# The first four attention tiles of a fused three-layer kernel: r and k turned on TensorE instead of loaded twice, and outputs written straight in x's layout

**Trace summary.** How to read it: one execution, slowest core, us unless ns; L and a number is a source line. 1 busy time by engine, 2 the same in 40 slices (tenths; PEclk the granted TensorE clock), 3 DMA queues, 4 the chain that set the end, 5 groups by cost and what they waited for, 6 DMA issues and landing times.

```text
span 672.3 us, 14837 instructions
## 1 busy us (share of the span) xinstructions
PE 667.3 (99%) x5577; PEld 567.1 (84%) x5577; DVE 433.3 (64%) x764; ACT 279.5 (42%) x448; POOL 195.1 (29%) x179
## 2 busy tenths in 40 slices
PE   9999999999999999999999999999999999999998
PEld 6887888888888888888888888888899999999998
DVE  7599784544545444545545443577788888888873
ACT  3654434232432324232422334444455554555552
POOL 7754433143303440333304101000122333333310
PEclk9999999999999999999999999999999999999999
DMA  8735651233204430323223120130244444444431
GB/s 213 226 104 154 184 145 39 73 95 84 83 0 116 115 88 8 82 82 96 69 54 101 37 87 1 37 89 32 70 164 144 164 148 148 157 153 153 153 127 47
DMA packets 46345, 69.25 MB, mean 103 GB/s; under 512 B 4961, under 2 KB 35170, under 8 KB 46306
## 3 DMA queue, kind: packets, MB, share of 16 engines
q1 hardware_dynamic: 44448, 63.99, 31.2%
q10 hardware_dynamic: 1858, 4.72, 2.4%
HBM read 48.50 MB, written 20.19 MB: 102 GB/s over the span
## 4 chain that ended last, share of the span: by engine, by line
PE 97%; DVE 2%; issue 1%; ACT 0%; POOL 0%; DVEq 0%; POOLq 0%
PE ps L1055 18%; PE ps L1057 17%; PE ps L1056 17%; PE ps L1231 15%; PE ps L1275 10%; PE ps L1281 5%; PE ps L1062 2%; PE ps L1050 2%; PE ps L1047 2%; PE ps L1046 2%; PE ps L1091 1%; PE ps L1145 1%; PE ps L1152 1%; PE ps L1080 1%; PE ps L1114 1%; PE ps L1070 1%
## 5 line engine op out<-in xcount | busy, mean ns | idle before, releaser
L883 DVE SCALAR_TENSOR_TENSOR ps<-ps,relus 128x512 f32<-128x512 f32 x96 | 67.0, 698 | 171.8 <-ACT relus L637 171.7
L637 ACT ACTIVATE relus<-ps 128x512 f32<-128x512 f32 x96 | 57.4, 598 | 238.6 <-PE ps L1057 233.0
L491 POOL TENSOR_TENSOR rkT<-rkT,decay 112x512 f32<-112x512 f32 x40 | 52.6, 1337 | 223.9 <-DMA rkT<-rk 217.2
L1055 PE MATMUL ps<-xT_hi,win_hi 128*128 128x512 f32 x270 | 105.0, 389 | 0.0
L1056 PE MATMUL ps<-xT_lo,win_hi 128*128 128x512 f32 x270 | 105.0, 389 | 0.0
L1057 PE MATMUL ps<-xT_hi,win_lo 128*128 128x512 f32 x270 | 105.0, 389 | 0.0
L1055 PE MATMUL ps<-g_hi,wout_hi 128*128 128x512 f32 x252 | 100.5, 399 | 0.0
L1057 PE MATMUL ps<-g_hi,wout_lo 128*128 128x512 f32 x252 | 98.2, 390 | 0.0
L1056 PE MATMUL ps<-g_lo,wout_hi 128*128 128x512 f32 x252 | 98.1, 389 | 0.0
L1231 PE MATMUL ps<-win_hi,xs 128*128 128x512 f32 x288 | 81.3, 391 | 0.0
L530 POOL TENSOR_TENSOR xs<-x2T,xs 128x384 fp32r<-128x384 f32 x24 | 24.3, 1016 | 164.9 <-ACT xs L682 164.9
(11 more groups left out here) (179 smaller groups left out, 1151.4 us busy)
## 6 DMA issues: line engine op xcount, KB each, us to landing
rkv<-tok SPq DMA_DIRECT2D x20, 576.0 KB, 5.0
ln_turned<-rkT SPq DMA_DIRECT2D x22, 512.0 KB, 2.7
rkT<-rk SPq DMA_DIRECT2D x44, 192.0 KB, 3.3
xT_hi<-ln_turned SPq DMA_DIRECT2D x44, 128.0 KB, 2.6
xT_lo<-ln_turned SPq DMA_DIRECT2D x44, 128.0 KB, 2.6
out<-rkv SPq DMA_DIRECT2D x24, 192.0 KB, 2.4
x_heads<-y_heads SPq DMA_DIRECT2D x40, 96.0 KB, 4.0
xT<-x_heads SPq DMA_DIRECT2D x20, 192.0 KB, 2.4
```

What stands on the lines that cost most here:

```text
L491: last = nc.gpsimd.tensor_tensor(mine, mine, decay[0:KR, a, :, HALF // 2:HALF // 2 + HALF].unsqueeze(2).to_broadcast([KR, PAIRS, 2, HALF]) ...
L637: nc.scalar.activation(relu, ps[:, HB0 + f % 2], ACT.Relu).then_inc(relu_done, 1)
L883: nc.vector.scalar_tensor_tensor(out=square, in0=square, scalar=0.0, in1=relu, op0=ALU.max, op1=ALU.mult).then_inc(square_done, 1)
L1055: nc.tensor.matmul(out_ap, w_hi, x_hi, start=first, stop=False)
```

**Timings so far.**

| what | value |
|---|---|
| time, median of three runs | 674.34 us |
| the profiled execution: time / span | 674.0 / 672.3 us |
| TensorE matmul busy | 667.3 us (99%) |
| VectorE busy | 433.3 us (64%) |
| ScalarE busy | 279.5 us (42%) |
| GpSimd busy | 195.1 us (29%) |
| first product of the first layer starts | 33.02 us |

**Computes.**

```python
for t in range(S):
    cur = einsum('bhd,bhe->bhde', u[None] * k[:, :, t], v[:, :, t])
    y[:, :, t] = einsum('bhd,bhde->bhe', r[:, :, t], state + cur)
    state = w[None, :, :, None] * state + einsum('bhd,bhe->bhde', k[:, :, t], v[:, :, t])
x = y.transpose(0, 2, 1, 3).reshape(3072, 384)
x = square(maximum(x @ w_in, 0)) @ w_out               # 384 -> 2048 -> 384
h = x @ w_in2                                          # 384 -> 1024
solu = h * softmax(h); ln = layernorm(solu) * g_ln
out = ln @ w_out2                                      # 1024 -> 384
```

**Patch.** It acts on the first four tiles alone. The second load of r and k is gone: TensorE turns the rows against the identity into PSUM (`early_turn`, 16 matmuls a tile), and VectorE's `scale` reads PSUM. The products r\*u\*k go to a spare place instead of over r. The outputs are computed as x's features by tokens in 32-row pieces (16 matmuls a tile, v as the weights; pieces that hold two heads take a small copy of v, `mixed`, and a second matmul), so the copy of the rows and their turning are gone. The states of tiles 1 to 3 are computed after `hidden(0, 0)` instead of ahead of it. 35 of the 37 products of zeros are gone. The small load of w is issued first, half of it on each of two queues. The zeroing of the padding rows is gone, and the small tables for the later tiles are written by ScalarE, after its first conversions of weights, instead of GpSimd; the first `attend` comes one column block later in the first layer.

```diff
-WARM_FIRST = 6
-WARM, WARM_WAIT, WARM_FIRST_OUTPUT = 26, 3, 5
-POOL_SETUP, POOL_TABLES = 7, 11
-POWERS_DONE, SETUP = 12, 14
+WARM_FIRST, WARM_WAITS = 2, (0, 0, 0, 0, 0, 0, 0)
+POOL_SETUP = 5
+POWERS_DONE, SETUP = 11, 13
...
+        def product_of(i, j):
+
+            if not early(i):
+                return rkv_of(i, j)[:, 0]
+            return xT_flat[:, 1152:1536] if j == 2 else raw(RAW_SLOTS - 1)[:, j % 2 * DM:(j % 2 + 1) * DM]
...
-        early_y = [xT_flat[:, 640 + n * DM:640 + (n + 1) * DM] for n in range(2)]
+        early_mixed = [xT_flat[:, 640 + n * PAIRS * BLOCK:640 + (n + 1) * PAIRS * BLOCK].rearrange("p (q n) -> p q n", n=BLOCK)
+                       for n in range(J)]
...
-            return ((5, 6), (0, 1), (2, 3), (4, 7))[j] if early(i) else (7, 6) if isinstance(i, int) and i == J else (7, HB0 + j % 2)
+            return ((5, 6), (0, 1), (4, 7), (2, 3))[j] if early(i) else (7, 6) if isinstance(i, int) and i == J else (7, HB0 + j % 2)
 
         def added_of(i, j):
 
-            return ps[:, (5, 6, 2, 4)[j], 0:PAIRS * D]
+            return ps[:, (6, 3, 7, 6)[j], 0:PAIRS * D]
+
+        def early_bank(j):
+
+            return (5, 1, 4, 2)[j]
+
+        def turned_bank(j):
+
+            return 2 if j else 0
...
+            sp.wait_ge(init_dve, 1)
+            sp.dma_start(w_col[HB:HB + D, 0, :], w_cols[1]).then_inc(ld_w, 16)
             load_rows(0, 0)
-            sp.wait_ge(init_dve, 3)
-            load_rk(0, 0)
             load_rows(1, 1)
-            sp.wait_ge(pool_ready, 1)
-            load_rk(1, 1)
             load_rows(2, 2)
-            sp.wait_ge(pool_ready, 2)
+            load_rows(3, 3)
             load_v(0)
-            load_rk(2, 2)
-            load_rows(3, 3)
-            load_rk(3, 3)
             for j in range(1, J):
                 load_v(j)
-            for n in range(RAW_SLOTS):
+            for n in range(RAW_SLOTS - 1):
                 load_w1(sp, n)
             for j in range(2):
                 sp.wait_ge(scores_done, j + 1)
                 load_rk(J + j, j)
+            sp.wait_ge(ruk_summed, J)
+            load_w1(sp, RAW_SLOTS - 1)
...
+                to = product_of(i, j)
+                nc.gpsimd.tensor_tensor(to, mine[:, 0], u_all[:], ALU.mult).then_inc(ru_done, 1)
                 pool.wait_ge(ru_done, i + 1)
-                nc.gpsimd.tensor_tensor(mine[:, 0], mine[:, 0], mine[:, 1], ALU.mult).then_inc(ruk_done, 1)
+                nc.gpsimd.tensor_tensor(to, to, mine[:, 1], ALU.mult).then_inc(ruk_done, 1)
...
+            diagonal(2)
+            decayed(1, 1)
             diagonal(3)
-            decayed(1, 1)
             pool.wait_ge(w1_hi_done, 1)
             nc.gpsimd.tensor_tensor(win_lo[:, 0:W1C], raw(0), f32(win_hi[:, 0:W1C]), ALU.subtract).then_inc(w1_lo_done, 1)
             for j in range(2, J):
                 decayed(j, j)
-            pool.wait_ge(early_y_done, J)
-            nc.gpsimd.memset(halves, 0.0).then_inc(attn_zeroed, 1)
-            tables()
-            pool.wait_ge(rkT_scaled, J)
+            pool.wait_ge(scores_done, J)
             pool.wait_ge(k_decay_ready, 2)
             for j in range(J):
...
-            def early_copy(j):
+            def mixed(j):
+                act.wait_ge(ld_v[j], 16)
+                if j == 0:
+                    act.wait_ge(mixed_zeroed, 1)
+                odd = rkv_of(j, j)[:, 2].rearrange("p (q n) -> p q n", n=2 * D)[:, :, D:D + BLOCK // 2]
+                nc.scalar.activation(early_mixed[j][:, :, BLOCK // 2:], odd, ACT.Copy).then_inc(mixed_ready, 1)
+
+            def early_hi(j):
                 act.wait_ge(early_y_done, j + 1)
-                nc.scalar.activation(early_y[j % 2], ps[:, banks_of(j, j)[0], 0:DM], ACT.Copy).then_inc(y_copied, 1)
-
-            def early_hi(j):
-                act.wait_ge(early_xT_done, j + 1)
                 nc.scalar.activation(xT_hi[:, :, j * C:(j + 1) * C],
-                                     ps[:, banks_of(j, j)[1], 0:DM].rearrange("p (k n) -> p k n", n=C),
+                                     ps[:, early_bank(j), 0:DM].rearrange("p (k n) -> p k n", n=C),
                                      ACT.Copy).then_inc(xT_hi_done, 1)
 
             diagonal(0)
             k_decays()
+            mixed(0)
             diagonal(1)
+            mixed(1)
             diagonal(2)
-            early_copy(0)
+            early_hi(0)
+            mixed(2)
+            w1_hi(0)
             diagonal(3)
-            early_copy(1)
-            w1_hi(0)
-            early_hi(0)
-            early_copy(2)
+            mixed(3)
             early_hi(1)
-            early_copy(3)
             early_hi(2)
             early_hi(3)
             w1_hi(1)
             w1_hi(2)
+            nc.scalar.activation(halves.rearrange("p a q n -> p (a q n)"), f32(g_hi[:, 0]), ACT.Copy).then_inc(half_tables, 1)
+            for half in range(2):
+                rows = slice(half * HALF, (half + 1) * HALF)
+                nc.scalar.activation(causal_half[rows], causal[rows, rows], ACT.Copy).then_inc(half_tables, 1)
+                nc.scalar.activation(places[rows], ident[rows, rows], ACT.Copy).then_inc(half_tables, 1)
...
             def scale(j):
-                loaded(dve, 0, j, j)
                 if j == 0:
                     dve.wait_ge(k_decayT_ready, 2)
-                nc.vector.tensor_tensor(rk_of(j, j)[0:KR], rk_of(j, j)[0:KR],
+                dve.wait_ge(early_turned, j + 1)
+                b = turned_bank(j)
+                nc.vector.tensor_tensor(rk_of(j, j)[0:KR], ps[0:KR, b:b + 2],
                                         decay[0:KR].rearrange("p a q n -> p a (q n)"), ALU.mult).then_inc(rkT_scaled, 1)
...
             sum_ruk(0, 0)
             scale(1)
             sum_ruk(1, 1)
+            scale(2)
             mask(0, 0)
-            scale(2)
             sum_ruk(2, 2)
+            scale(3)
             mask(1, 1)
             link(nc.vector.tensor_tensor(w_chunk[:], up[:, :, HALF:HALF + 1].to_broadcast([P, PAIRS, 2]),
                                          up[:, :, 0:HALF:HALF // 2], ALU.mult))
             assert count[0] == SETUP + 1, count
-            scale(3)
             sum_ruk(3, 3)
             mask(2, 2)
             mask(3, 3)
             early_lo(0)
-            update_state(0, 0)
             early_lo(1)
             early_lo(2)
-            update_state(1, 1)
             early_lo(3)
-            update_state(2, 2)
-            update_state(3, 3)
+            update_state(0, 0)
             dve.wait_ge(w1_lo_done, 1)
             w1_lo(1)
+            for j in range(1, J):
+                update_state(j, j)
             w1_lo(2)
...
+            def update_early(j):
+                update(j, j).then_inc(att_done, 1)
+
+            def early_turn(j):
+
+                rows = rkv_of(j, j).rearrange("p a n -> p (a n)")
+                pe.wait_ge(ld_rkv[j], 16)
+                if j > 1:
+                    pe.wait_ge(rkT_scaled, j)
+                for a in range(2):
+                    for q in range(PAIRS):
+                        for half in range(2):
+                            first, n = a * DM + (2 * q + half) * D, D if half else HB
+                            last = nc.tensor.matmul(ps[half * HB:half * HB + n, turned_bank(j) + a, q * C:(q + 1) * C],
+                                                    rows[:, first:first + n], ident[:], start=True, stop=True,
+                                                    skip_group_check=True)
+                last.then_inc(early_turned, 1)
             def early_outputs(j):
-                a, bank = attn_of(j, j), banks_of(j, j)[0]
+
+                a, v = attn_of(j, j), rkv_of(j, j)[:, 2]
                 pe.wait_ge(ld_v[j], 16)
+                pe.wait_ge(mixed_ready, j + 1)
                 pe.wait_ge(masked, 2 * j + 2)
-                for h in range(H):
-                    last = nc.tensor.matmul(ps[:, bank, h * D:(h + 1) * D], a[h % 2][:, h // 2],
-                                            rkv_of(j, j)[:, 2, h * D:(h + 1) * D], start=True, stop=True)
+
+                def to(b):
+                    k, group = b // BLOCKS, b % BLOCKS
+                    return ps[group * BLOCK:(group + 1) * BLOCK, early_bank(j), k * C:(k + 1) * C]
+
+                for b in range(KT * BLOCKS):
+                    part, h = b % 3, 2 * (b // 3) + (b % 3 > 0)
+                    if part == 1:
+                        source = early_mixed[j][:, b // 3]
+                    else:
+                        source = v[:, b * BLOCK:(b + 1) * BLOCK]
+                    nc.tensor.matmul(to(b), source, a[h % 2][:, h // 2], start=b < BLOCKS, stop=part != 1,
+                                     skip_group_check=True)
+                for q in range(PAIRS):
+                    b = 3 * q + 1
+                    last = nc.tensor.matmul(to(b)[0:BLOCK // 2], v[:, b * BLOCK:b * BLOCK + BLOCK // 2], a[0][:, q],
```

(130 more changed lines are left out.)

2 lines of the change are left out of this document (removed).

**Estimate beforehand.** TensorE, busy 99% of the span, was taken as the bound; a first product 3.4 us earlier, less 1.5 us of updates and perhaps 0.3 of wait, nets about 1.6 to 2 us: 672.3 us, range 669.0 to 677.0.

**Outcome.** New time over old: 0.9927, so faster.

The changed kernel takes 670.06 us (median of five runs, 667.80 to 670.54) against 674.34 us: ratio 0.9927, 95% interval 0.9910 to 0.9944. It is faster by 4.3 us. The profiled execution took 668.24 us with a span of 666.5 us, 5.8 us less than the one before; it is one of two runs near 668, while three lie near 670.3.

A forecast was written before the change was run, and what follows sets the result against it.

The forecast's parts named there:

- within 0.5%: Whole kernel: the case that the time stays within 0.5% of the kernel before, chance 0.56.
- The price of the outputs: TensorE, first four tiles: a tile's new outputs take 1.1 us instead of 1.95, with the copy and turning behind gone.
- the first 13 us: Start of the prelude: turn 0 runs from 6.3 to 10.4 us and scores 0 come near 13.5.
- masks and diagonals: VectorE and ScalarE, behind the turns: they set the rest, with last output at 29 us and first product near 29.6.
- the 1.2 GHz level: TensorE early in the run: lower clock until about 12 us, doubling the first turn and half of the second.
- The early w: Start of the decay chain: w is issued first, so it starts about 1 us before its 5.19 us.
- The dummies filled waits: TensorE ahead of 33.02 us: 35 of 37 dummies go, but they filled waits for the other engines.
- The rival that TensorE would stay at the lower level through the prelude: Without dummies, turns, scores and outputs all double, time about 681 us; slower by over 0.5% had 0.14.
- Turning instead of loading: TensorE, first four tiles: four turns of about 2.1 us, 8.4 in all; row loads no longer queue behind turned ones.
- What was given back: Behind the first product: three state updates follow it (1.5 us), and weight conversion may add 0.3 us of wait.

**Why the prediction was right on the side and the range, and 2.2 us short.**

**The outcome.** Forecast was 672.3 us (669.0 to 677.0), with "within 0.5%" likeliest and 0.30 for a larger gain. Measured were 670.06 us, ratio 0.9927 (0.9910 to 0.9944): inside the range, on the side of the forecast, but in the case that had 0.30.

**The main cause is the path of the outputs.** With the outputs put back into rows, and all else of the change kept, the kernel took 674.77 us (ratio to the kernel before 1.0006, 0.9992 to 1.0021), and the first product of the first layer moved from 25.59 to 31.01 us. With the new outputs in the kernel before, and only the order that goes with them, it took 671.98 us (0.9962, 0.9947 to 0.9978), with the first product at 28.26 instead of 33.02 us. An early w alone in the kernel before was not run; but the early w together with the turns and all else except the outputs is the kernel of 674.77 us. Without the new outputs it brings no gain in time; its first product is 2.0 us earlier than before, and 1.5 us of that are three state updates moved behind it. The stretch from the first scores to the first product separates the kernels. Dummies are the products of zeros; the tiny ones have 16 columns instead of 512.

| kernel | first scores, us | first product, us | stretch, us | time, us |
|---|---|---|---|---|
| before | 12.75 | 33.02 | 20.3 | 674.34 |
| before, 35 dummies left out | 12.22 | 32.21 | 20.0 | 675.13 |
| changed, outputs in rows | 10.03 | 31.01 | 21.0 | 674.77 |
| changed, w loaded late | 14.63 | 31.86 | 17.2 | 675.85 |
| changed, r and k loaded again, 24 dummies | 11.32 | 26.57 | 15.3 | 675.73 |
| the same, with 116 tiny products | 13.98 | 28.90 | 14.9 | 672.28 |
| before, new outputs and their order | 13.96 | 28.26 | 14.3 | 671.98 |
| changed | 10.04 | 25.59 | 15.6 | 670.06 |

Every kernel with the old outputs needs 20 to 21 us for it, every one with the new outputs 14 to 17. The clean pair is the changed kernel with and without the new outputs (15.6 and 21.0), whose first scores start alike. In the first two rows the stretch also holds three state updates (1.5 us) that come later in the others, and in the rows with 13.96 and 13.98, above all, dummies held the scores back while the other engines went on. A tile's outputs take TensorE 1.0 us instead of 1.8 (start to start), four turnings of 0.5 us are gone, and so is the chain copy, turn, split behind the last tile.

**The price of the outputs was right.** The prediction put a tile at 1.1 us because matmuls on small pieces of the array overlap; measured were 1.0. Here 32 records in pieces of 32 and 16 columns took about 1.0 us where 32 records of the turns, in pieces of 64 and 48, took 1.9. The Trainium skill's page "TensorE: Matmul & The Clock Gate", section "Part 3: Packing small matmuls — row/col tiling", says that matmuls on different tiles of the array run at the same time; by these two durations the trace agrees.

**The step that was mis-sized is the first 13 us.** The prediction had the first scores at 13.5 us; they came at 10.04, and 3.5 of the 4.0 us by which its first product (29.6) was late arose there. The stretch behind them, 16.1 us, was nearly right (15.6), in part by luck: the prediction let the masks and diagonals on VectorE and ScalarE set it, but between the first scores and the last output TensorE waited only 0.33 and 0.15 us for VectorE and was otherwise busy. Two terms of the first 13 us failed. The broadcast of u was placed from the trace of the kernel before, where it started at 4.24 us, but there it stood behind six dummies; with two of them it started at 2.90, when u had landed, and the first turn at 4.65 instead of 6.3. And the 1.2 GHz level was expected until about 12 us: the first turn did run at it (3.4 us for 32 records, from 4.65 until the second began at 8.09), but the second took 1.95 us, until 10.04, so the level had risen soon after 8.1. The earlier start makes 1.65 us of the 3.5, the two turns 1.8 (5.4 us instead of 7.2).

**The early w was sized too small; in the changed kernel the gain depends on it.** The prediction let the powers of w start about 1 us earlier; they started 2.4 us earlier, and their tables were complete 4.3 us earlier (5.66 instead of 9.98 us). With w loaded late in the changed kernel, the time was 675.85 us and the gain was gone. In the changed kernel all rows are requested at once, and a late w reaches VectorE at 6.58 us instead of 2.76. Its six multiplications on VectorE then run beside GpSimd's products of r, u and k and take 5.38 us instead of 1.66. The reading, made from the changed kernel's trace, that the tables have 2.8 us of slack was wrong, since it took their duration for fixed. The Trainium skill's page "SBUF — State Buffer", section "Who interferes with whom", says that a VectorE instruction with two inputs in SBUF contends with a GpSimd instruction that reads SBUF; the trace agrees: 1.66 us without, 5.38 with. Other runs fit: 2.34 us in the kernel before, where GpSimd starts at 6.57 us, in the midst of the six, and 1.66 us again in the run with the new outputs in the kernel before, where w was late too (5.48 us) but tiny products on TensorE held back the spread of u, and with it GpSimd's products, until 8.05. By these runs what counts is that the powers are done before GpSimd's products begin; loading w early is one way to it.

**The dummies filled waits, as predicted.** Left out of the kernel before, they brought the first product forward by 0.8 us and did not shorten the time (ratio 1.0018, 1.0003 to 1.0033). The rival that TensorE would stay at the lower level through the prelude did not happen in the changed kernel: the turns kept it busy. In the kernel before without its dummies, where TensorE idled 7.3 us before the first scores, it did happen for about 5 us, until the second scores at 17.18 (1.98 us for 16 records that otherwise take 1.09).

**Turning instead of loading is a small part.** With the second load back, and 24 dummies for the turns, the first product came 1.0 us later (26.57). The time of that run, 675.73 us, does not price it, because TensorE idled twice for 2.0 us at turns of the loop; up to these turns the run was 1.2 us behind the changed kernel. With a longer program the idling in the loop was gone and the time 672.28 us, with the first product at 28.90.

**What was given back.** Forecast were 1.8 us, for the late updates and a wait for weights. In the profiled execution 0.9 us had gone by 44.77 us, the first attention inside the layer: the updates took 1.2 us, no wait for weights was seen, and a wait of 0.5 us that the kernel before has there was gone. Another 0.8 us had gone by 162 us. The lead was 7.4 us at the first product, then 6.6, then 5.8 up to the end. The medians differ by only 4.3. What separates the changed kernel's runs near 668 from those near 670.3 us no trace here shows; that stays open. So does the exact split between the early scores and the outputs: taken away singly, w costs 6.3 us at the first product and the outputs 5.4, more together than the 7.4 gained.

**What to carry to other kernels.**

Where a result is turned only because of the layout in which a product left it, compute it in the layout that its reader wants, in pieces that share the array: it saves the turning, the copy and the handovers behind the last tile, which is where the chain ends. Before changing the order of loads, look for the smallest transfer that a long serial chain waits for, and issue it first; and do not call the time behind a chain of small VectorE operations slack without looking at what GpSimd does when the chain slides. When a kernel's time disagrees with the point where its prelude ends, look for idle TensorE inside the loop before judging the edit.

**What the runs showed of the hardware that was not expected.**

- TensorE idled 1.96 and 1.95 us at two turns of a loop whose instructions were not touched, with no releaser in the profile; with another number of matmuls ahead of the loop the idling was absent. Shorter ones of 0.2 to 1.2 us, also without a releaser, stand in all of the variants, nearly all ahead of the loop, and in neither the kernel before nor the changed one; so part of what the variants lost, up to 2.9 us of such short stretches in one of them, may not be the price of their edits. That the place of the program's instructions is the cause is an inference from one pair of kernels.
- The granted clock reads 1.00 in the first 10 us of the kernel before, where 512 columns took 0.42 us, the 1.2 GHz level; in the changed kernel with w loaded late, after an idle stretch of 3.57 us, it read 0.60 (16 to 18 us), and the matmuls showed the lower level.
- 105 matmuls of 16 columns in two groups took 3.36 us (60) and 2.57 us (45), 0.056 to 0.057 us each. A matmul of zeros with 512 columns took 0.42 us in the same part of the kernel before, so a 32nd of the columns took about a seventh of the time.
